# Chunk attention and two feed-forward networks: first tile's loads over three queues, the first network's weights cut by ScalarE and VectorE

**Trace summary.** How to read it: one execution, slowest core, us unless ns; L and a number is a source line. 1 busy time by engine, 2 the same in 40 slices (tenths; PEclk the granted TensorE clock), 3 DMA queues, 4 the chain that set the end, 5 groups by cost and what they waited for, 6 DMA issues and landing times.

```text
span 1724.8 us, 27275 instructions
## 1 busy us (share of the span) xinstructions
PE 1688.7 (98%) x9576; PEld 1381.0 (80%) x9576; DVE 987.8 (57%) x1514; ACT 430.1 (25%) x696; POOL 480.2 (28%) x718
## 2 busy tenths in 40 slices
PE   6899999999999999999999999999999999999997
PEld 5678888888888888888888888888888888888885
DVE  4874757666575657465434355565556555565551
ACT  1222222222222222222222222132113221232221
POOL 5977667677676400000400000000000000000001
PEclk8899999999999999999999999999999999999999
DMA  7534534344443412120515555526553565436521
GB/s 169 149 87 115 121 105 99 98 123 107 113 114 106 92 49 40 44 44 25 196 31 147 179 171 156 146 76 190 171 154 97 166 174 150 123 88 182 145 59 41
DMA packets 267565, 200.15 MB, mean 116 GB/s; under 512 B 202656, under 2 KB 202656, under 8 KB 265376
## 3 DMA queue, kind: packets, MB, share of 16 engines
q1 hardware_dynamic: 248672, 132.18, 30.4%
q0 software_dynamic: 17600, 57.69, 10.3%
q10 hardware_dynamic: 1152, 8.39, 1.2%
HBM read 155.19 MB, written 42.99 MB: 115 GB/s over the span
## 4 chain that ended last, share of the span: by engine, by line
PE 95%; DVE 2%; SPq 1%; DMA 1%; issue 0%; ACT 0%; POOL 0%; DVEq 0%; ACTq 0%
PE acc L483 40%; PE hb L483 37%; PE ab L483 15%; PE ab L525 1%; SPq L286 1%; PE ab L501 1%; DVE tmp L945 1%; DMA kn<-in_k 1%; DVE tmp L923 0%; DVE hid L948 0%; POOL out L451 0%; PE acc L512 0%; DVE total L919 0%; DVE pt L934 0%; DVE qt L897 0%
## 5 line engine op out<-in xcount | busy, mean ns | idle before, releaser
L483 PE MATMUL acc<-hid,w 128*128 128x512 f32 x1728 | 427.0, 396 | 1.8 <-DVE hid L948 1.8
L483 PE MATMUL hb<-x,w 128*128 128x512 f32 x1728 | 419.4, 391 | 3.7 <-DVE kt L897 2.8
L483 PEld LDWEIGHTS hb<-x,w 128*128 128x128 f32 x1728 | 324.2, 188 | 73.4 <-DVE kt L897 3.6
L483 PEld LDWEIGHTS acc<-hid,w 128*128 128x128 f32 x1728 | 321.6, 189 | 71.9 <-issue 2.2
L483 PE MATMUL acc<-w,hid 128*128 128x512 f32 x1296 | 303.6, 389 | 0.0
L483 PEld LDWEIGHTS acc<-w,hid 128*128 128x128 f32 x1296 | 243.3, 188 | 50.5
L945 DVE TENSOR_TENSOR tmp<-tmp 128x512 f32<-128x512 f32 x144 | 118.5, 823 | 286.4 <-ACT tmp L745 264.9
L483 PE MATMUL hb<-xc,w_slot 128*128 128x512 f32 x1008 | 246.2, 389 | 0.1
L483 PE MATMUL ab<-xc,w_slot 128*128 128x512 f32 x1008 | 246.0, 389 | 0.0
L483 PEld LDWEIGHTS hb<-xc,w_slot 128*128 128x128 f32 x1008 | 189.1, 188 | 39.9 <-issue 0.7
L483 PEld LDWEIGHTS ab<-xc,w_slot 128*128 128x128 f32 x1008 | 189.2, 188 | 39.2
(11 more groups left out here) (103 smaller groups left out, 1397.9 us busy)
## 6 DMA issues: line engine op xcount, KB each, us to landing
w_slot<-sums SPq DMA_DIRECT2D x384, 256.0 KB, 2.9
sums<-cut_out POOLq DMA_DIRECT2D x96, 256.0 KB, 3.0
vn<-in_v SPq DMA_DIRECT2D x144, 64.0 KB, 2.5
out<-y_out POOLq DMA_DIRECT2D x72, 128.0 KB, 2.8
qn<-in_q SPq DMA_DIRECT2D x128, 64.0 KB
kn<-in_k SPq DMA_DIRECT2D x128, 64.0 KB
mid<-y_raw ACTq DMA_DIRECT2D x8, 1024.0 KB, 4.1
b_raw<-mid POOLq DMA_DIRECT2D x4, 2048.0 KB, 8.8
```

The lines of the kernel that those rows point to most:

```text
L483: mm = nc.tensor.matmul(dst, stat[a], mov[b], start=first and i == 0, stop=last and i == 2, skip_group_check=more)
```

**Starting point.**

- time, median of 3 runs: 1725.99 us (1725.73 to 1726.19)
- the profiled execution: 1726.4 us, span 1724.8 us
- TensorE (PE) busy: 1688.7 us, 98% of the span
- VectorE (DVE) busy: 987.8 us, 57%
- GpSimd (POOL) busy: 480.2 us, 28%
- ScalarE (ACT) busy: 430.1 us, 25%

**Task.**

```python
scores = scale * (q_c @ k_c.T)            # 8 heads of 64, chunks of 64 tokens
attn = exp(scores - max(scores)); attn /= sum(attn) + 1e-9
x = (attn @ v_c) as (4608 tokens, 512)
h = maximum(x @ w_in, 0)                  # 512 -> 2048
x = (h * h) @ w_out                       # 2048 -> 512
g = x @ w_gate                            # 512 -> 1536
out = (g * sigmoid(g) * (x @ w_val)) @ w_out2
```

**Patch.** The first tile's q, k and v get buffers of their own in memory that is free until later, and their loads are issued from SyncE (q and v), ScalarE (k of units 0 and 1) and GpSimd (k of units 2 and 3). The lots of the first network's weights are still loaded by GpSimd's queue, but ScalarE rounds their high part and VectorE subtracts for the low part: lots 0 to 2 between the first tile's attention units, and lot f + 3 in the place of O f of the first tile, behind the other work of that place. In every tile ScalarE now squares what it has rectified and then rounds the square, and VectorE only subtracts; before, VectorE squared too. GpSimd begins its later cutting when all lots are split. The last tile's output is stored from SyncE's queue in four transfers in place of eight from GpSimd's, and the transposes of the identity in the head are fewer. The first tile and the last full one of the first network stand outside the loop.

```diff
         END2 = XC_AT + 28 * KB
         qn = place("qn", [P, 2, COLS], F32, at)
         kn = place("kn", [P, 2, COLS], F32, at + 2 * KB)
+        q_first, k_first, v_first = (place(f"{n}_first", [P, 2, COLS], F32, at_x1 + 2 * KB * i) for i, n in enumerate("qkv"))
         qt = place("qt", [P, COLS], F32, at + 4 * KB)
         kt = place("kt", [P, COLS], F32, at + 5 * KB)
         pt = place("pt", [P, COLS], F32, at + 6 * KB)
...
         chunk = lambda g: slice(CHUNK * g, CHUNK * g + CHUNK)
         counted = lambda n: not (isinstance(n, int) and n == 0)
         QK_UNIT, V_UNIT = 32 * 2 * SLICES, 32 * 2
-        loads = lambda unit, n, c: unit // 2 * (n - c % 2) + unit
+        loads = lambda unit, n, c: unit // 2 * (n - UNITS - c % 2) + unit
         OUTS = 16 * 2 * SUBS
+
+        def q_of(n):
+            return (qn if n < 2 else q_first)[:, n % 2, :]
+
+        def k_of(n):
+            return (kn if n < 2 else k_first)[:, n % 2, :]
+
+        def v_of(n):
+            return (vn if n < 2 else v_first)[:, n % 2, :]
+
+        def load_first(engine, n, keys):
+
+            dst, src = (k_of(n), k) if keys else (q_of(n), q)
+            for i in range(SLICES):
+                head, features = 2 * n + SQ * i // D, slice(SQ * i % D, SQ * i % D + SQ)
+                engine.dma_start(dst[SQ * i:SQ * i + SQ, :].rearrange("r (g d) -> r g d", d=SQ),
+                                 of_tile(src)[0, 0, head][:, features].rearrange("(g r) d -> r g d", r=SQ)
+                                 ).then_inc((k_loaded_first if keys else q_loaded_first)[n], 32)
         def steps_under(end):
...
                         elif after != "none":
                             load(n + c + lead, after, c + lead - UNITS)
-            load_qk(0, (0, 0), 0)
-            load_qk(1, (0, 0), 1)
-            load_v(0, (0, 0), 0)
-            serve(0, (0, 0), (0, 1))
+            def load_v_first(n):
+                for b, h2 in QUADRANTS:
+                    sp.dma_start(v_of(n)[half(h2 ^ b), :].rearrange("r (g b d) -> r g b d", b=2, d=D)[:, :, b, :],
+                                 of_tile(v)[0, 0, 2 * n + h2].rearrange("(g b r) d -> b r g d", b=2, r=CHUNK)[b]
+                                 ).then_inc(v_loaded_first[n], 16)
+
+            load_first(sp, 0, False)
+            load_first(sp, 1, False)
+            load_v_first(0)
+            load_first(sp, 2, False)
+            load_v_first(1)
+            load_first(sp, 3, False)
+            load_v_first(2)
+            load_v_first(3)
+            load_qk(UNITS, (0, 1), 0)
+            load_qk(UNITS + 1, (0, 1), 1)
+            load_v(UNITS, (0, 1), 0)
             with sp.Fori(0, PAIRS - 1) as j:
                 serve(UNITS * (2 * j + 1), (j, 1), (j + 1, 0))
                 serve(UNITS * (2 * j + 2), (j + 1, 0), (j + 1, 1))
...
             with sp.Fori(0, PAIRS) as p:
                 serve_pair(p)
+            for s in range(SUBS):
+                sp.wait_ge(o_dve if s % 2 else o_act, 2 * (TILES - 1) + s // 2 + 3)
+                sp.dma_start(out_tile[PAIRS - 1, 1][P * s:P * s + P], y_out[:, s, :]).then_inc(last_stored, 16)
+            sp.wait_ge(last_stored, 16 * SUBS)
+
         @block.gpsimd
         def _(pool):
...
                 else:
                     pool.dma_start(w1_raw[g][:, 1, 1, :].rearrange("p (f n) -> p f n", f=2), w_out1_v[g]).then_inc(w1_loaded[i], 16)
-            def cut_w1(i):
-                pool.wait_ge(w1_loaded[i], 16)
-                cut(w1[i // 2], w1_raw[i // 2], slice(i % 2, i % 2 + 1), w1_hi, w1_lo, i + 1)
-
-            def cut(w, raw, parts, hi, lo, count):
-
-                nc.gpsimd.tensor_scalar(w[:, parts, 0, :], raw[:, parts, 1, :], 1.0, 1.0, ALU.mult, ALU.mult).then_inc(hi, 1)
-                pool.wait_ge(hi, count)
-                nc.gpsimd.tensor_tensor(w[:, parts, 1, :], raw[:, parts, 1, :], f32(w[:, parts, 0, :]),
-                                        ALU.subtract).then_inc(lo, 1)
-
             nc.gpsimd.memset(ident[:, :], 0.0).then_inc(ready, 1)
             pool.wait_ge(ready, 1)
             nc.gpsimd.affine_select(out=ident[:, :], in_=ident[:, :], compare_op=ALU.not_equal, fill=1.0, base=0,
                                     pattern=[[-1, P]], channel_multiplier=1).then_inc(ready, 1)
-            pool.wait_ge(qk_loaded[0], QK_UNIT)
+            load_first(pool, 2, True)
+            load_first(pool, 3, True)
+            pool.wait_ge(q_loaded_first[1], QK_UNIT // 2)
             load_w1(0)
-            cut_w1(0)
-            pool.wait_ge(qk_loaded[0], 2 * QK_UNIT)
+            pool.wait_ge(q_loaded_first[2], QK_UNIT // 2)
             load_w1(1)
+            pool.wait_ge(q_loaded_first[3], QK_UNIT // 2)
             load_w1(2)
-            for i in range(1, 2 * G1):
-                if i + 2 < 2 * G1:
-                    load_w1(i + 2)
-                cut_w1(i)
+            for i in range(W1_FIRST, 2 * G1):
+                pool.wait_ge(w1_loaded[i - 2], 16)
+                load_w1(i)
+            pool.wait_ge(w1_lo, 2 * G1)
             def cut_piece(n, kind, g, kt, h):
...
             with pool.Fori(0, PAIRS - 2) as p:
                 store_pair(p, True)
             store_pair(PAIRS - 2, False)
-            store_pair(PAIRS - 1, False)
-            pool.wait_ge(out_stored, OUTS * TILES)
+            store_tile(GROUPS2(PAIRS - 1, 0), store_rows(PAIRS - 1, 0))
+            pool.wait_ge(out_stored, OUTS * (TILES - 1))
         @block.tensor
...
                     nc.tensor.transpose(acc[3][:, block_of(i % SUBS)], ident[:, :], ident[:, :])
             pe.wait_ge(ready, 2)
-            keep_warm(34)
+            keep_warm(22)
             before_score(0, True)
             score(0)
-            keep_warm(34)
+            keep_warm(24)
             def first_hidden(f, c):
...
             def relu_square(t, f):
                 act.wait_ge(h_psum, F1 * t + f + 1)
                 act.wait_ge(h_sq, F1 * t + f + 1)
-                act.wait_ge(h_hi, F1 * t + f + 1)
                 nc.scalar.activation(tmp0[:, :], hb[f % 2][:, :], ACT.Relu).then_inc(h_relu, 1)
                 act.wait_ge(h_relu, F1 * t + f + 3)
+                act.wait_ge(h_lo, F1 * t + f + 1)
+                nc.scalar.activation(tmp1[:, :], tmp0[:, :], ACT.Square).then_inc(h_sq, 1)
+                act.wait_ge(h_sq, F1 * t + f + 2)
                 act.wait_ge(y_step, F1 * t + f + 1)
-                nc.scalar.activation(hid1[:, f % RING1, 0, :], tmp0[:, :], ACT.Square).then_inc(h_hi, 1)
-
-            def tile1(j, p, more):
+                nc.scalar.activation(hid1[:, f % RING1, 0, :], tmp1[:, :], ACT.Copy).then_inc(h_hi, 1)
+
+            def round_w1(i):
+                act.wait_ge(w1_loaded[i], 16)
+                nc.scalar.activation(w1[i // 2][:, i % 2, 0, :], w1_raw[i // 2][:, i % 2, 1, :], ACT.Copy).then_inc(w1_hi, 1)
+
+            def tile1(j, p, more, first=False):
                 t = 2 * j + p
                 for place, (kind, f) in enumerate(ROW):
                     if kind == "H" and (f < F1 or more):
                         relu_square(t, f)
+                    if first and kind == "O" and f + W1_FIRST < 2 * G1:
+                        round_w1(f + W1_FIRST)
                     for c, part in behind(place) if more else []:
                         n = UNITS * (t + 1) + c
                         if part == SCORE:
...
                     act.wait_ge(y_lo, DC // 2 * t + DC // 2)
                     act.dma_start(mid[j, p], y_raw[p][:, :, :].rearrange("p c n -> p (c n)")).then_inc(mid_stored[p], 16)
+            load_first(act, 0, True)
+            load_first(act, 1, True)
             exps(0, PROB_AHEAD[0])
             for n in range(UNITS):
                 evac_pt_ahead(n)
                 if n + 1 < UNITS:
                     exps(n + 1, PROB_AHEAD[(n + 1) % 2])
                 evac_x(n, 0, n, 0, True)
+                if n < W1_FIRST:
+                    round_w1(n)
             for f in range(LAG):
                 relu_square(0, f)
-            with act.Fori(0, PAIRS) as j:
-                for p in range(2):
-                    tile1(j, p, True)
+            tile1(0, 0, True, True)
+            with act.Fori(0, PAIRS - 1) as j:
+                tile1(j, 1, True)
+                tile1(j + 1, 0, True)
+            tile1(PAIRS - 1, 1, True)
             tile1(PAIRS, 0, False)
...
             dve.sem_inc(c_silu, SIG_AHEAD)
             dve.sem_inc(c_act, BEFORE_A)
-            def turn_qk(n, c):
-                dve.wait_ge(qk_loaded[c % 2], loads(QK_UNIT, n, c))
+            def turn_qk(n, c, ahead=False):
+                if ahead:
+                    dve.wait_ge(q_loaded_first[n], QK_UNIT // 2)
+                    dve.wait_ge(k_loaded_first[n], QK_UNIT // 2)
+                else:
+                    dve.wait_ge(qk_loaded[c % 2], loads(QK_UNIT, n, c))
                 if counted(n):
                     dve.wait_ge(scores, n)
-                for dst, src in ((qt, qn), (kt, kn)):
```

(71 more changed lines are left out.)

**Effect.** The kernel needs nearly the same time, 0.36% more.

The changed kernel takes 1732.57 us (median; 1729.37 to 1735.24) against 1726.24 us before: the ratio is 1.0036, 95% interval 1.0025 to 1.0046, so it is slower by 6.3 us. The profiled execution has a span of 1730.5 us, 5.7 us more than the 1724.8 us of before. Four landmarks in the two traces split these 5.7 us; O1 and O12 are output blocks of the first tile.

The account below looks back on a forecast made before the run. The prediction took TensorE to run without a gap past 92 us, so only the time before it and the last stores could change: 1726 - 20 + 24 + 5 - 2 = 1733 us; it forecast 1732 us, range 1716 to 1745.

Parts of the forecast that it names:

- The head: Before the end of the fourth hidden block: three queues and VectorE undisturbed by GpSimd bring it from 64.6 to 43-45 us, 20 less.
- The pauses: First tile, ahead of hidden blocks 4 to 14: TensorE waits 31 us for weight subtractions against about 7 before, 24 more.
- strongest way to the other side: First tile: TensorE keeps its clock and VectorE's work overlaps the pauses, losing 12 us, not 29; 1716 us; chance of faster 0.28.
- The clock: First tile, matmuls behind the six pauses: twelve take 4.80 us behind a pause, 2.88 otherwise; 5 us added.
- The tail: Last stores: eight issues of 4.15 us become four from another queue, 2 us less.
- The steady tiles: Tiles after the first: stay bound by TensorE though their square moves to ScalarE; no change in the sum.

**Why the kernel became slower by the 6 us that were forecast.**

The direction, the time and the main cause were right. The main cause of the measured outcome is that in the first tile the subtraction of each weight lot stands on VectorE as the last work of the place (the turn of one block in the tile's order) directly ahead of the hidden block that waits for it, so that TensorE stands still six times: with the same operations spread so that every lot is cut several places ahead, the kernel took 1694.08 us in place of 1732.57. These 38.5 us took away what the early loads had gained.

- **The head.** The prediction gave the own buffers and three queues, and VectorE free of GpSimd's cutting, 20 us up to the end of the fourth hidden block. It came 19.8 us earlier (64.56 to 44.77 us), though the fourth q landed at about 20.4 us where 18 was forecast. With the cutting put back on GpSimd it still came 16.5 us earlier. Of these, 13.2 lie ahead of the last attention unit's part of the first hidden blocks and are the loads', with the fewer transposes of the identity; 3.3 lie behind it, in blocks whose square had moved to ScalarE, which the prediction did not count in the head. So the loads are about two thirds of the gain. VectorE's operations on 128x512 with two inputs in SBUF, the core's main on-chip memory, took 0.69 us once GpSimd no longer cut beside them; before, two groups of them took 1.6 and 2.2 us on average from 51 to 92 us, while its transposes took the same 0.436 us in both. By the Trainium skill, page "SBUF — State Buffer", section "SBUF: two separate sides", VectorE and GpSimd contend for one shared port pair, held for a whole instruction, where VectorE reads two inputs in that memory and GpSimd reads it too. The trace agrees: a product of 128x512 that began at 52.52 us took 2.77 us beside a GpSimd subtraction that ran from 52.34 to 54.73.
- **The pauses.** For TensorE's waits ahead of hidden blocks 4, 6, 8, 10, 12 and 14 the prediction worked out 2.7, 4.6, 8, 2.8, 4.6 and 8 us by following VectorE's order place by place; the trace has 2.35, 4.21, 7.92, 2.09, 4.22 and 7.92, 28.7 us in place of 31. Cutting a lot ahead of the eight transposes of its place shortened just the two long ones, to 4.18 us, and the kernel by 7.9 us (4.4 in the traced executions). The prediction's strongest way to the other side, that VectorE's work would overlap the pauses, fell: VectorE was busy for only 58.13 of the 118 us from 42 to 160 us, but the lot's turn came late. Ahead of hidden block 8 it was rounded at 84.4 us and its subtraction began at 88.98, behind the softmax and the transposes; and this work stands behind the subtraction for a hidden block, ahead of which VectorE sat idle for ScalarE's three operations.
- **The clock.** The cost of clock behind the pauses was mis-sized: 5 us forecast, 9.9 us measured as the sum over the six blocks behind the pauses (4.60, 4.61, 5.30, 3.02, 4.42 and 5.19 us against 2.88). The granted clock in these blocks was 0.62, 0.62, 0.52, 1.00, 0.65 and 0.53 of full; with the lots spread it was 1.00 from 42 to 160 us. With the pauses gone both losses went: 28.7 + 9.9 = 38.6 us expected, 38.5 measured.
- **The tail.** Mis-sized: the prediction counted only issues, 2 us. The new stores alone, in the kernel before, gave 8.9 us. Four transfers from GpSimd's queue gave 2.2 us and eight from SyncE's 5.3; the step that the prediction left out is that the span ended 8.6 to 9.05 us after the last issue of GpSimd's queue and 2.1 to 2.2 us after that of SyncE's.
- **The steady tiles.** The prediction left them at TensorE's pace. TensorE indeed shows no idle time there, but from the first store of a tile's result to the eighth it took 657.1 us before and 658.7 after. The four traces with the old loop have 657.0 to 657.5 and the four with the new one 658.6 to 659.5: some 0.3 us a tile that is not explained. Whether it is ScalarE's square or the shape of the loop was not tried.

Together, for the head, the first tile, the steady tiles and the tail: -19.8 + 32.7 + 1.7 - 9.0 = +5.6 us. The prediction had -20 + 24 + 5 - 2 = +7 and forecast 1732 us. For the first tile it added 31 us of pauses and 5 of clock and took off about 7 that the kernel before lost over the same blocks, 29 us in all. Against the kernel with the lots spread, where the stretch from the second output block to the thirteenth took 66.8 us, the changed kernel lost 38.6 us there and the kernel before 5.9, which makes 32.7. So the first tile was 3.7 us and the steady tiles 1.7 us too small, and the tail's gain was 7 us too small; these errors stand against each other, and that the forecast met the time within 1 us is in part luck.

**What to carry to other kernels.**

When work moves to an engine with idle time, ask in which place of that engine's order it will stand and who waits for it there: VectorE, idle half the time, cost 38.5 us because each lot was its last task ahead of the block that needed it, and with the same tasks a few places earlier one pause of 0.6 us was left. Walk the order by hand with the durations that a trace shows; here that gave each pause to within 0.8 us. Where stores end the program, look at the time between the last issue and the end of the span, not at the issues alone.

**What the runs showed of the hardware.**

The end after a last store depends on the queue far more than I had expected: 8.6 and 9.05 us from the last issue's end with GpSimd's, 2.1 and 2.2 us with SyncE's, for the same 1 MB. In the trace of the kernel before the last bytes of the output moved at about 1717.5 us, 7 us ahead of the end of the span, and in the changed kernel about 1 us ahead of it; what fills the 7 us the traces don't show. The Trainium skill, page "DMA: Bandwidth & Descriptors", section "Latency and other measured facts", gives about 1 us to the first byte from GpSimd's queue and 0.6 us from SyncE's. A difference of 0.4 us does not account for the 6.5 us between 8.6 and 2.1.

A pause's length alone did not set what the clock cost: behind 2.09 us of idle time the next block took 3.02 us at a granted clock of 1.00 in the changed kernel, and behind 2.08 us it took 4.37 us at 0.66 in the kernel with the lots ahead of the transposes.
